# Four quarters of TensorE in turn, and a new order of one round, in a delta-rule kernel

**Profile.** The page is one execution under the profiler, slowest core; times in us unless marked ns, Lnnn a source line. Parts: engine busy times, 40 slices in busy tenths (PEclk is TensorE's granted clock), DMA queues, the critical chain, the costliest instruction groups (busy, mean ns, idle before and its releaser), DMA issues.

```text
span 561.7 us, 19680 instructions
## 1 busy us (share of the span) xinstructions
PE 529.8 (94%) x8274; PEld 467.2 (83%) x8274; DVE 340.9 (61%) x630; ACT 269.2 (48%) x590; POOL 143.3 (26%) x202
## 2 busy tenths in 40 slices
PE   7789999999999998998995988999999999999997
PEld 4577899998999987997632357999999999999997
DVE  3847758769768689642572248565565655655653
ACT  4862655665565642342311073454454544544542
POOL 9934244443445363560000334000000000000000
PEclk9975899999999999997998898999999999999999
DMA  9941333355332225665999900010010010100101
GB/s 146 166 76 27 63 61 67 67 135 108 57 68 49 56 40 158 179 192 169 343 372 374 367 4 1 0 58 0 0 56 0 18 38 0 56 0 0 57 1 56
DMA packets 91178, 51.74 MB, mean 92 GB/s; under 512 B 72512, under 2 KB 85984, under 8 KB 91104
## 3 DMA queue, kind: packets, MB, share of 16 engines
q1 hardware_dynamic: 87232, 48.47, 32.7%
q0 software_dynamic: 1152, 1.59, 1.5%
q10 hardware_dynamic: 2720, 0.59, 0.8%
HBM read 45.91 MB, written 4.72 MB: 90 GB/s over the span
## 4 chain that ended last, share of the span: by engine, by line
PE 82%; DVE 6%; DMA 4%; POOL 4%; ACT 2%; issue 2%; SPq 0%; DVEq 0%; POOLq 0%; ACTq 0%
PE turned L1399 6%; PE turned L1398 6%; PE turned L1397 6%; PE mixed L460 4%; PE deep L468 4%; PE turned L437 4%; PE deep L1382 4%; PE kept L476 4%; PE turned L446 4%; PE deep L501 3%; PE mixed L1397 3%; DMA w<-in_moe_w_dram 3%; PE mixed L1398 3%; PE turned L530 3%; PE kept L1399 3%; PE mixed L1399 3%
## 5 line engine op out<-in xcount | busy, mean ns | idle before, releaser
L1440 DVE TENSOR_TENSOR g_full<-leaked,deep 128x512 f32<-128x512 f32 x96 | 66.0, 688 | 91.3 <-ACT leaked L1415 90.7
L1415 ACT ACTIVATE leaked<-deep 128x512 f32<-128x512 f32 x96 | 57.5, 600 | 105.9 <-PE deep L1382 105.9
L1445 DVE TENSOR_TENSOR g_lo<-g_full,g_hi 128x512 fp32r<-128x512 f32 x96 | 70.9, 738 | 0.2
L868 DVE TENSOR_TENSOR state<-state,deep 64x768 f32<-64x768 f32 x46 | 43.7, 951 | 37.9 <-PE deep L468 37.1
L1397 PE MATMUL turned<-w_hi,g_hi 128*128 128x384 f32 x192 | 64.4, 336 | 0.0
L1399 PE MATMUL turned<-w_hi,g_lo 128*128 128x384 f32 x192 | 64.3, 335 | 0.0
L1398 PE MATMUL turned<-w_lo,g_hi 128*128 128x384 f32 x192 | 64.3, 335 | 0.0
L1420 ACT CAST g_hi<-g_full 128x512 fp32r<-128x512 f32 x96 | 58.8, 612 | 3.5 <-DVE g_full L1440 3.5
L360 POOL TENSOR_TENSOR bridge<-gram,constants 128x256 f32<-128x256 f32 x24 | 15.1, 630 | 97.7 <-PE turned L437 97.7
L1382 PE MATMUL deep<-c_stack,m_stack 128*128 (+1 forms) x96 | 37.9, 399 | 0.0
L250 ACT COPY gram<-deep 32x256 f32<-32x256 f32 x88 | 32.1, 365 | 11.4 <-PE deep L501 10.4
(11 more groups left out here) (205 smaller groups left out, 1098.3 us busy)
## 6 DMA issues: line engine op xcount, KB each, us to landing
w<-in_moe_w_dram SPq DMA_DIRECT2D x24, 512.0 KB, 4.5
w<-in_moe_w_dram SPq DMA_DIRECT2D x6, 1536.0 KB, 14.3
v_raw<-in_v_dram SPq DMA_DIRECT2D x96, 48.0 KB, 2.1
out_dram<-out_sb SPq DMA_DIRECT2D x24, 192.0 KB, 1.9
k_raw<-in_k_dram SPq DMA_DIRECT2D x88, 48.0 KB, 3.0
w_in_sb<-in_moe_w_in_dram SPq DMA_DIRECT2D x4, 768.0 KB, 12.5
w_out_sb<-in_moe_w_out_dram SPq DMA_DIRECT2D x4, 768.0 KB, 13.2
q_raw<-in_q_dram SPq DMA_DIRECT2D x56, 48.0 KB, 2.2
```

The source lines that it names most:

```text
L868: nc.vector.tensor_tensor(own, own, gain[:, :, :, par, :], ALU.add).then_inc(state_ready, 1)
L1415: nc.scalar.mul(leaked[k % 2][:], h_ps[k % SLOTS][:], LEAK).then_inc(scaled_done, 1)
L1440: nc.vector.tensor_tensor(g_full[k % 2][:], leaked[k % 2][:], h_ps[k % SLOTS][:], ALU.max).then_inc(max_done, 1)
L1445: nc.vector.tensor_tensor(g_lo[slot][:], g_full[(k - 1) % 2][:], g_hi[slot][:].bitcast(F32), ALU.subtract).then_inc(lo_done, 1)
```

**Timings so far.**

- times of 3 runs: 557.59, 560.63, 562.91 us
- profiled execution: 563.5 us, span 561.7 us, mean granted TensorE clock 0.96
- TensorE busy: 529.8 us (94%)
- VectorE busy: 340.9 us (61%)
- ScalarE busy: 269.2 us (48%)
- GpSimd busy: 143.3 us (26%)
- chain that ended last: TensorE 82%, VectorE 6%, DMA 4%, GpSimd 4%, ScalarE 2%

**Task.**

```python
# attention with a delta rule: B, H, S, D = 4, 8, 768, 48
k_n = k / (np.linalg.norm(k, axis=-1, keepdims=True) + 1e-06)
for t in range(S):
    y[:, :, t] = np.einsum('bhd,bhde->bhe', q[:, :, t], state)
    v_old = np.einsum('bhde,bhd->bhe', state, kt)
    state = state + bt[:, :, :, None] * np.einsum('bhd,bhe->bhde', kt, vt - v_old)
# x: 3072 tokens x 384; soft mixture of 8 experts, 32 slots, 384 -> 1024 -> 384
logits = x @ phi
d = exp(logits - logits.max(0)); d /= d.sum(0) + 1e-09
slot_input = (d.T @ x).reshape(E, S_per_e, D)
slot_out[e] = np.maximum(slot_input[e] @ w1[e], 0.0) @ w2[e]
c = exp(logits - logits.max(1)); c /= c.sum(1) + 1e-09
x = c @ slot_out
# feed forward, 384 -> 2048 -> 384
h = x @ w_in
out = np.maximum(0.01 * h, h) @ w_out
```

**Patch.** Before, the two quarters of TensorE on the diagonal took all 64x64 products in turn. Now the cross terms and the join write the other half of the partitions (`half(1 - c)`), and their products alternate with those of the new values and of the outputs, so that four quarters are named in turn. The order of a round is new: queries are turned after the old outputs, the turned outputs stand before the state change (from `LATE` = 14 on, after the join), and keys are turned last but for the grams. The state is added in four parts by VectorE. Turned outputs and logits go to `turned[1]`, or late to `turned[0]`, and no longer to `mixed`. ScalarE copies the cross terms in two halves. Pieces of the expert weights are loaded with at most two under way, and some of the second layer's are loaded earlier.

```diff
+    LATE = NTILE - LEAD - 1
+
+    def x_bank(t):
+        return turned[0] if LATE <= t + 1 < NTILE else turned[1]
...
+        def paced(load, e, f):
+            i = sum(sent) % 2
+            if sent[i]:
+                sp.wait_ge(piece_loaded[i], 16 * sent[i])
+            load(e, f, piece_loaded[i])
+            sent[i] += 1
...
+            if g in (16, 18, 20):
+                paced(piece, 1, (g - 16) // 2)
             if g in (17, 19, 21):
-                piece(3, (g - 17) // 2)
+                paced(piece, 2, (g - 17) // 2)
+                paced(piece, 3, (g - 17) // 2)
+            if g == 19:
+                sp.wait_ge(bridge_ready, GROUP * (NBATCH - 1))
+                paced(piece, 7, 0)
             if g == 20:
                 sp.wait_ge(inv_t_made, NBATCH)
                 sp.wait_ge(inv_tok_ready, NBATCH)
-            if g in (20, 21, 22):
-                piece(5, g - 20)
+                for f in range(2):
+                    paced(piece, 5, f)
+            if g == 21:
+                paced(piece, 5, 2)
+                paced(piece, 6, 0)
             if g == 22:
                 sp.wait_ge(bridge_ready, NTILE)
-                piece(7, 0)
+                paced(piece, 7, 1)
+                paced(piece, 6, 1)
+                paced(part_of_second, 1, slice(0, 2))
+                paced(part_of_second, 2, slice(0, 2))
+                paced(part_of_second, 2, slice(2, 5))
...
         def old_values(g):
-            pe.wait_ge(state_ready, 2 * g + 2)
-            if g > 1:
-                pe.wait_ge(turn_ready, g - 1)
...
+        def wait_cross(g, t):
             pe.wait_ge(blocks_ready, 4)
             pe.wait_ge(inv_t_made, t // GROUP + 1)
             pe.wait_ge(bridge_ready, t + 1)
             pe.wait_ge(kT_ready, done(g + LEAD + (1 if g >= 0 else 2)))
-            for h, c in both:
-                last = nc.tensor.matmul(turned[0][half(c), h * C:(h + 1) * C], bridge[half(c), h].rearrange("p b c -> p (b c)"),
-                                        inv_t[t // GROUP % 2][half(c), h * GROUP + t % GROUP, :], start=True, stop=True)
-            last.then_inc(cross_full, 1)
-
-        def join(g, t):
...
+        def wait_join(g, t):
             pe.wait_ge(cross_ready, t + 1)
             pe.wait_ge(first_ready, t + 1)
-            pe.wait_ge(qT_ready, done(g + LEAD + (1 if g >= 0 else 2)))
-            for h, c in both:
-                last = nc.tensor.matmul(turned[1][half(c), h * C:(h + 1) * C], first_half[half(c), h].rearrange("p b c -> p (b c)"),
-                                        cross[half(c), h // 2 * 2:h // 2 * 2 + 2, :].rearrange("p r c -> p (r c)"),
-                                        start=True, stop=True)
-            last.then_inc(join_full, 1)
-
-        def new_values(g):
+            pe.wait_ge(qT_ready, done(g + LEAD + 2))
+            if 0 < g < LATE:
+                pe.wait_ge(turn_ready, g)
+
+        def join_of(h, c):
+            return nc.tensor.matmul(turned[1][half(1 - c), h * C:(h + 1) * C], first_half[half(c), h].rearrange("p b c -> p (b c)"),
+                                    cross[half(c), h // 2 * 2:h // 2 * 2 + 2, :].rearrange("p r c -> p (r c)"),
+                                    start=True, stop=True)
...
+        def cross_and_values(g, t):
+            wait_cross(g, t)
+            wait_values(g)
+            for h, c in both:
+                last_value, last_cross = value_of(g, h, c), cross_of(t, h, c)
+            last_value.then_inc(u_full, 1)
+            last_cross.then_inc(cross_full, 1)
...
+        def join_and_outputs(g, t):
+            wait_join(g, t)
+            pe.wait_ge(masked, g + 1)
+            for h, c in both:
+                last_join, last_output = join_of(h, c), output_of(g, h, c)
+            last_join.then_inc(join_full, 1)
+            last_output.then_inc(y_full, 1)
...
+        def logits(t, home):
             for f in range(KD):
-                last = nc.tensor.matmul(mixed[:, DM:DM + NS], x_turn[t % 2][:, f * P:(f + 1) * P], phi_sb[:, f, :],
+                last = nc.tensor.matmul(x_bank(home)[:, DM:DM + NS], x_turn[t % 2][:, f * P:(f + 1) * P], phi_sb[:, f, :],
                                         start=(f == 0), stop=(f == KD - 1))
             return last
         def turned_outputs(t):
             pe.wait_ge(x_ready, t + 1)
+            pe.wait_ge(qT_ready, done(t + LEAD + 3))
             if t > 0:
                 pe.wait_ge(turn_ready, t)
-                logits(t - 1)
+                logits(t - 1, t)
             for f in range(KD):
-                last = nc.tensor.transpose(mixed[:, f * P:(f + 1) * P], x_all[:, t, f * P:(f + 1) * P], ident)
+                last = nc.tensor.transpose(x_bank(t)[:, f * P:(f + 1) * P], x_all[:, t, f * P:(f + 1) * P], ident)
             last.then_inc(turn_full, 1)
...
+            t, ahead = tile(g + 1), tile(g + LEAD + 1)
             if g > 0:
                 old_values(g)
+                old_outputs(g)
             else:
                 new_values(g)
-            if g > 0:
-                old_outputs(g)
-            if g in (EARLY + 4, EARLY + 5):
-                pe.wait_ge(early_step, 3 if g == EARLY + 4 else 5)
-            if (t := tile(g + 1)) is not None:
-                cross_terms(g, t)
-            if g > 0:
-                new_values(g)
-            else:
-                keep_warm()
-            if (t := tile(g + 1)) is not None:
-                join(g, t)
-            if g == EARLY + 3:
+            if g == EARLY + 4:
                 pe.wait_ge(early_step, 1)
                 nc.tensor.transpose(early_turned_at, tile_max[:, 0, :], ident).then_inc(early_turned, 1)
-            if g == EARLY + 4:
-                pe.wait_ge(early_step, 4)
+            if g == EARLY + 5:
                 pe.wait_ge(ones_ready, 1)
                 nc.tensor.matmul(early_spread_at, ones[0:NS, :], max_diag[:], start=True, stop=True).then_inc(early_spread, 1)
             if g == 0:
+                cross_terms(g, t)
                 keep_warm()
-            if g + 1 < NTILE:
+                pe.wait_ge(pads_ready, 2)
+            if ahead is not None:
+                turned_queries(g, ahead)
+            if g > 0 and t is not None:
+                cross_and_values(g, t)
+            elif g > 0:
+                new_values(g)
+            if 0 < g < LATE or t is None:
+                turned_outputs(g - 1)
+            if t is not None:
+                if g in (EARLY + 4, EARLY + 5):
+                    pe.wait_ge(early_step, 4 if g == EARLY + 4 else 5)
                 state_change(g)
+                join_and_outputs(g, t)
             else:
                 pe.wait_ge(u_ready, g + 1)
-            if g > 0:
+                outputs(g)
+            if g >= LATE and t is not None:
                 turned_outputs(g - 1)
-            outputs(g)
-            if (t := tile(g + LEAD + 1)) is not None:
-                turned_keys(g, t)
-                if g == 0:
-                    pe.wait_ge(pads_ready, 2)
-                turned_queries(g, t)
+            if ahead is not None:
+                turned_keys(g, ahead)
...
         def keep_cross(t):
             act.wait_ge(cross_full, t + 1)
-            nc.scalar.copy(cross[:], turned[0][:, 0:H * C].rearrange("p (h c) -> p h c", c=C)[:, :, HALF:]).then_inc(cross_ready, 1)
+            for c in range(2):
+                last = nc.scalar.copy(cross[half(c)], turned[0][half(1 - c), 0:H * C].rearrange("p (h c) -> p h c", c=C)[:, :, HALF:])
+            last.then_inc(cross_ready, 1)
         def keep_join(t):
             act.wait_ge(join_full, t + 1)
             act.wait_ge(blocks_ready, 4)
             for b in range(B):
                 last = nc.scalar.copy(whole_t[t % 2][part(b), :, b % 2, HALF:].rearrange("p (h r) c -> p h r c", r=2),
-                                      turned[1][part(b), 0:H * C].rearrange("p (h x c) -> p h x c", x=4, c=HALF)[:, :, 0:4:3, :])
+                                      turned[1][part((b + 2) % B), 0:H * C].rearrange("p (h x c) -> p h x c", x=4, c=HALF)[:, :, 0:4:3, :])
             last.then_inc(join_ready, 1)
...
         for g in range(NTILE):
+            t, ahead = tile(g + 1), tile(g + LEAD + 1)
             if g == 0:
                 keep_values(g)
-            if (t := tile(g + 1)) is not None:
                 keep_cross(t)
+            if ahead is not None:
+                keep_q(ahead)
             if g > 0:
                 keep_values(g)
-            if (t := tile(g + 1)) is not None:
-                keep_join(t)
-            if (m := batch_at(g, UNPACK)) is not None:
-                square_roots(m)
+                if t is not None:
+                    keep_cross(t)
             if g == EARLY + 5:
                 act.wait_ge(early_step, 5)
                 nc.scalar.activation(d_tok[:, 0:EARLY], d_tok[:, 0:EARLY], ACT.Exp).then_inc(early_exp, 1)
             if g == EARLY + 6:
                 act.wait_ge(early_step, 6)
```

(157 more changed lines are left out.)

12 lines of the change are left out of this document (6 added, 6 removed).

**After the run.** Change in run time: +2.4%.

The changed kernel takes 575.96 us, the median of 4 runs (569.34 to 576.54), beside 561.77 us for the kernel before on the same chip (557.59 to 563.12, 4 runs). The ratio is 1.0239 with a 95% interval of 1.0144 to 1.0333: slower, though the interval leaves open whether by more than 2%. The profiled execution is the fastest of the four, 569.34 us, so its trace shows the direction and the places of the loss but not all of its size.

The account below looks back on a forecast made before the run. TensorE was taken to bound most of the token loop, VectorE ending last in later rounds. 560.6 - 20 + 5 - 4 + 3 - 1 gave about 543 us, stated as 541 for a possibly better pace; 8 times in 10 between 527 and 555.

Parts of the forecast that it names:

- Step 1: Token loop: TensorE limits most full rounds, 10.05 us each with hardly a gap, so only shorter groups save time there.
- VectorE's late work: Later rounds: VectorE's solve and state adds end last, so shorter groups give little there; 5 us taken off the gain.
- Step 2: Products on four quarters in turn: 22 to 24 ns each, 0.9 us a round, some 20 us saved over 23 rounds.
- Step 3: Later rounds: fillers at the waits and outputs' home outside the values' bank win back perhaps 4 us of idle time.
- The 3 us forecast for the late rounds: Last ten rounds: nothing between values and state change, so a copy of about half a microsecond shows; 3 us lost.
- Step 4: TensorE's clock: the prediction's sum has no term for it.
- Step 5: After the loop: the 17.55 us wait for second-layer weights moves along whole; better placed loads may give a microsecond.
- The named way to a slower result: Row-half neighbours load weights in turn, pace 30 or 34 ns, later results stall rounds: 570 us; slower by over 1%: 0.08.

**Why the prediction was wrong.**

The prediction was 541 us, faster by 3.5%; measured were 576 us, slower by 2.4%. What failed is the path through a full round, which it took to be TensorE's alone, and the clock, which it put at nothing; the gain of the shorter groups it put at half its size.

**The main cause.** TensorE no longer sets the pace of a round in which VectorE has norms, and each longer wait costs a spell of half clock on top. In the new order TensorE has 5.0 us of its own work between the end of the state change and the new values, where it had 6.8. Once in four rounds VectorE must in that stretch add to the state, wait 0.6 to 0.9 us for ScalarE's square roots, do the norms of a batch (3.0 to 4.0 us) and form the residual. TensorE then stood idle for up to 3.1 us and behind that worked at half clock for 7 to 10 us. Over 22 rounds its idle time rose from 6.1 to 26.0 us and its time at half clock from 4.4 to 46.8 us, which is 20 + 21 = 41 us lost, while the 22 rounds became only 4.8 us longer, so shorter groups gained about 36 us. Three waits right behind norms and the spells after them are 7.4 us of that idle time and 27 us at half clock, about half of the loss; the rest is shorter waits for the residual, for the copy of `u` and for nothing that the profile shows, and three more spells.

With the norms of four batches left out, and the wait for the square roots with them, the kernel took 556.4 us in place of 576.0. The other way round, 2.9 us more work on VectorE ahead of four residuals made the kernel before take 589.3 us in place of 559.1. With all work kept and the residual moved ahead of the norms it took 563.9 us; the idle time did not fall by that (31.4 us in 22 rounds) but moved to waits for the state, and the gain came from the half clock, 27 us in place of 47. So it is the length of VectorE's work in these rounds, and not its order alone, that no longer fits.

**Step 1, TensorE is the limit of a full round: right for the kernel before, not for the one after.** The prediction took the limit before for the limit after. It took a full round to be held up by TensorE alone, with VectorE's late work worth 5 us. Rounds of 10.05 us had room for the 9 to 10 us that VectorE works in a round with norms or a solve; rounds of 8.04 us don't. It saw VectorE ending last only in the later rounds. The place to look was the gap between the state adds and the next residual, since the order of the round had changed, and not the share of busy time.

**Step 2, the pace of four quarters: right in kind, half its size.** Foretold were 22 to 24 ns a product and 0.9 us a round, from the 21 ns of products on strips of 128x32. Measured were 15 ns, twice the speed of two quarters, and an undisturbed round fell by 1.7 us, from 9.72 to 8.04. With two quarters put back in the new order the pace was 31 ns and the kernel took 608.4 us, 32 more. The strips were no measure for this. They stream 96 columns each, these products 48 or 32; whether that is the reason was not tried. The Trainium skill, in TensorEngine Tiling (Array Packing), section Tiling Modes, calls the 64x64 tiles four independent tiles that load weights and multiply in parallel, and the trace agrees with its 15 against 30 ns. The Trainium skill, in TensorE: Matmul & The Clock Gate, Part 3 (Packing small matmuls), lets a weight load overlap running products only when the row groups differ. Here each product shares its row half with a neighbour and differs from it in the column half, and at 15 ns a product, with loads and products of one row half under way at once in the timeline, they overlapped: the measurement decides.

**Step 3, work put at the waits wins back 4 us of idle time: wrong in sign.** Idle time rose by 20 us. The turned outputs, moved in front of the state change, and the cross terms, now taken together with the values, were missing behind it, where TensorE waits for VectorE; the queries stand there before and after the change. The 3 us forecast for the late rounds, where nothing stands between the values and the state change, was well sized: the trace has 4.0 us in seven waits for the copy of `u`.

**Step 4, the clock: not in the sum at all.** This was the costliest omission. Every idle microsecond was counted once. The traces show 3.00 us idle at full clock and then 6 us at 0.50 (1.2 GHz) while TensorE was busy without a break. The Trainium skill, in TensorE: Matmul & The Clock Gate, Part 1, says that the throttled state is the default and that activity releases it; the trace agrees, with its fall behind both waits of 3 us. How long a wait must be isn't settled by these runs: one of 1.3 us was followed by a spell, one of 2.1 us was not. From run to run the time goes with the clock: the kernel with the norms left out took 550.7 us at a mean clock of 0.953 and 558.5 us at 0.936.

**Step 5, the weight loads: the wait behind the loop did not simply move along.** The prediction hoped for a microsecond from better placed loads. Its 17.55 us was the length of the transfer on the chain; TensorE's own wait for it was 5.8 us. This wait, for the second group of second-layer weights, rose from 5.8 to 10.2 us, since pacing held DMA at 225 GB/s from 275 to 290 us, against 373 before. With the second layer's pacing taken out it was 4.1 us, and the kernel took 567.1 us; the intervals overlap, so the size of that gain is not settled.

**The named way to a slower result** was that neighbours on one row half load their weights one behind the other. It did not happen; the slower result came by VectorE and the clock.

Left open: three of the half-clock spells, near 78, 242 and 259 us, follow waits of 0.8, 2.1 and 1.0 us that the profile puts to nothing it shows. The kernel before has one like it at 256 us. What causes them was not tried, nor were the square roots moved back alone. The profiled run of the changed kernel was its fastest, 5.8 us over the kernel before where the medians differ by 14; what the other runs lost beyond that, at mean clocks of 0.911 to 0.919 beside its 0.921, is in no trace. The changed kernel was not run again beside the others; each was measured against the kernel before, whose medians were 558.3 to 561.8 us.

**What to carry to other kernels.**

When a change shortens the engine that is the limit, lay the other engines' lumps (work that comes every few rounds) into the new gaps, each between the result that it waits for and the one that waits for it, before counting the gain. Count an idle stretch of a few microseconds on TensorE together with the low clock behind it: here a round with 3 us of idle time took 6.4 us more than the undisturbed one behind it. Products of 64x64 on all four quarters in turn are worth having, twice the pace of two, once the rest keeps up.

**What the runs showed of the hardware.**

- Four 64x64 quarters named in turn gave a product every 15 ns (64 in 0.95 us); two diagonal quarters in turn, or the same quarter twice and then the other, gave 30 and 31 ns. Neighbours on the same rows did not hold each other up.
- Eleven waits of TensorE in the loop, in five of these kernels, lasted 2.5 to 5.8 us, and within each or up to 2 us behind it the granted clock fell from full to 0.50, though TensorE was busy again. Shorter waits differed: after 1.2 us at 164 us and 1.3 us at 138 us it fell, after 1.25 us at 185 us and 2.1 us at 187 us it did not. Such a spell lasted 3 to 14 us. In the kernel with the norms left out, runs at 0.953 and 0.936 were 8 us apart.
- The same small VectorE operations of 32 columns took 0.18 to 0.21 us in one batch (160.8 to 161.4 us) and 0.53 to 0.59 us in another (120.8 to 122.5 us). GpSimd was at work during the slow ones; the cause was not tested.
